# Moving the activation's negative part from VectorE to ScalarE in a fused attention and two-layer kernel, with its first and last stages reordered

**Profiler page.** The page is one execution under the profiler, slowest core; times in us unless marked ns, Lnnn a source line. Parts: engine busy times, 40 slices in busy tenths (PEclk is TensorE's granted clock), DMA queues, the critical chain, the costliest instruction groups (busy, mean ns, idle before and its releaser), DMA issues. The chain is left out here.

```text
span 1757.0 us, 30249 instructions
## 1 busy us (share of the span) xinstructions
PE 1733.8 (99%) x10402; PEld 1571.2 (89%) x10402; DVE 1248.8 (71%) x2206; ACT 937.9 (53%) x1749; POOL 531.9 (30%) x530
## 2 busy tenths in 40 slices
PE   8899999999999999999999999999999999999998
PEld 7899999999999999999998878888888888888887
DVE  7866676657766677576646878777777777777775
ACT  4533333333333333333346677777767676767675
POOL 3333332323323332333332323232323232222222
PEclk9999999999999999999999999999999999999999
DMA  9423332324323233232244010100000000101000
GB/s 240 121 75 72 81 83 67 84 60 94 77 66 88 66 88 73 63 89 59 55 134 133 1 48 1 48 1 35 15 25 24 15 33 1 48 0 48 0 25 24
DMA packets 269605, 103.75 MB, mean 59 GB/s; under 512 B 221344, under 2 KB 245920, under 8 KB 269472
## 3 DMA queue, kind: packets, MB, share of 16 engines
q1 hardware_dynamic: 267120, 101.50, 22.1%
q10 hardware_dynamic: 2352, 0.59, 0.2%
HBM read 69.90 MB, written 32.15 MB: 58 GB/s over the span
## 5 line engine op out<-in xcount | busy, mean ns | idle before, releaser
L1230 POOL TENSOR_TENSOR ga_lo<-g_a,ga_hi 128x288 fp32r<-128x288 f32 x256 | 216.4, 845 | 606.5 <-ACT ga_hi L743 606.5
L1239 POOL TENSOR_TENSOR gb_lo<-g_b,gb_hi 128x512 fp32r<-128x512 f32 x144 | 189.5, 1316 | 537.4 <-ACT gb_hi L786 537.4
L542 PE MATMUL hid<-xa_hi,w_hi 128*128 128x288 f32 x960 | 287.9, 300 | 0.4 <-DVE g_a L1035 0.4
L737 ACT ACTIVATE e_a<-e_a 128x288 f32<-128x288 f32 x256 | 113.5, 444 | 322.5 <-DVE e_a L1027 322.0
L542 PE MATMUL hid<-xa_hi,w_lo 128*128 128x288 f32 x960 | 283.1, 295 | 0.0
L542 PE MATMUL hid<-xa_lo,w_hi 128*128 128x288 f32 x960 | 282.7, 294 | 0.0
L570 PE MATMUL acc<-ga_hi,w_hi 128*128 128x288 f32 x1024 | 280.1, 295 | 0.0
L571 PE MATMUL acc<-ga_hi,w_lo 128*128 128x288 f32 x1024 | 279.9, 295 | 0.0
L607 PE MATMUL acc<-w_hi,gb_hi 128*128 128x512 f32 x576 | 229.5, 398 | 4.1 <-ACT x_sb L751 2.5
L592 PE MATMUL hid<-xb_hi,w_lo 128*128 128x512 f32 x576 | 227.4, 395 | 0.0
L592 PE MATMUL hid<-xb_lo,w_hi 128*128 128x512 f32 x576 | 227.2, 394 | 0.0
(11 more groups left out here) (134 smaller groups left out, 3408.0 us busy)
## 6 DMA issues: line engine op xcount, KB each, us to landing
p_t<-prob_t SPq DMA_DIRECT2D x135, 96.0 KB, 2.1
pt_lo<-p_t SPq DMA_DIRECT2D x45, 288.0 KB, 2.8
x_t<-x_sb SPq DMA_DIRECT2D x64, 144.0 KB, 1.8
xb_lo<-x_t SPq DMA_DIRECT2D x9, 1024.0 KB, 5.0
out<-out_sb SPq DMA_DIRECT2D x36, 256.0 KB, 2.0
q_raw<-in_q SPq DMA_DIRECT2D x240, 36.0 KB, 1.9
kv_raw<-in_k SPq DMA_DIRECT2D x32, 256.0 KB, 4.8
kv_raw<-in_v SPq DMA_DIRECT2D x64, 128.0 KB, 6.5
```

The costliest lines, as they stand in the source:

```text
L542: last = mm(hid[f % 2][:, 0:UN], w[:, f, c * P:(c + 1) * P], x[half][:, c, :], start=(n == 0), stop=(n == 3 * KT - 1))
L737: nc.scalar.activation(e_a[:, f % 2, :], e_a[:, f % 2, :], ACT.Exp).then_inc(exp_done, 1)
L1230: nc.gpsimd.tensor_tensor(ga_lo[:, f % 2, :], g_a[:, f % 2, :], ga_hi[:, f % 2, :].bitcast(F32), ALU.subtract).then_inc(ga_lo_done, 1)
L1239: nc.gpsimd.tensor_tensor(gb_lo[f // 2 % 2][:, f % 2, :], g_b[:, f % 2, :], gb_hi[f // 2 % 2][:, f % 2, :].bitcast(F32), ALU.subtract).the ...
```

**Starting point.**

- time before, median of 3 runs: 1757.72 us (1754.59 to 1759.08)
- the profiled execution's own time: 1758.73 us
- its span in the profile: 1757.0 us
- PE busy: 1733.8 us, 99% of the span
- DVE busy: 1248.8 us, 71%
- ACT busy: 937.9 us, 53%
- POOL busy: 531.9 us, 30%
- mean granted clock of TensorE: 0.996

**Reference program.**

```python
k_p = k.reshape(B, H, Sp, 8, D).mean(axis=3)
v_p = v.reshape(B, H, Sp, 8, D).mean(axis=3)
scores = (1 / sqrt(D)) * q @ k_p^T
attn = exp(scores - max(scores)); attn = attn / (sum(attn) + 1e-09)
x = (attn @ v_p) -> (4608, 512)

h = x @ w1_in
g = where(h > 0.0, h, exp(minimum(h, 0.0)) - 1.0)
x2 = g @ w1_out

h = x2 @ w2_in
P = a[0] + a[1] * h + a[2] * h2 + a[3] * h3        # h2 = h*h, h3 = h2*h
Q = 1.0 + abs(b[0]) * abs(h) + abs(b[1]) * h2
out = (P / (Q + 1e-06)) @ w2_out
```

**Modification.**

- In all steps of the first layer ScalarE makes the negative part itself: it reads the PSUM tile, writes Relu(-h), and then Exp of minus that, which is exp(min(h, 0)). `elu_min` is gone from VectorE.
- In the prologue the first unit's q is issued from SyncE between k and v, instead of from ScalarE's queue; the last rows of v are loaded once instead of three times and are spread to three groups of partitions by the matmul that sums them (`ident3`, which GpSimd writes); the sums of the values come ahead of the first turn of the probabilities, with 20 idle transposes before them (`BUSY_SOFTMAX`); values come ahead of probabilities on ScalarE and VectorE too; the weights are loaded in another order beside q.
- In the first pair the loads and sums of k and v pieces have other steps, and in the first unit's steps 8 to 11 the split of a weight comes last.
- At the change of layers the last eviction of the first layer comes ahead of the second slice's logarithm and exponential, and five of the second layer's weight splits are spread over ten steps instead of five.
- The last slice of the last tile is done in two halves of 256 tokens (`up_b_last`, `down_b_last`, `part`), and its four accumulators are evicted as each is complete, by ScalarE and VectorE in turn, and stored from two queues.

```diff
@@ -62,14 +62,15 @@
 KV_LOAD = [(0, 0), (0, 0), (0, 4), (0, 7), (0, 7), (0, 10), (0, 10), (0, 13), (0, 14), (1, 0), (1, 4)]
-KV_POOL0 = [(0, 8), (0, 9), (0, 10), (0, 12), (0, 13), (1, 0), (1, 1), (1, 3), (1, 4), (1, 6), (1, 7)]
-KV_LOAD0 = [(0, 4), (0, 5), (0, 9), (0, 10), (0, 11), (0, 13), (0, 14), (1, 1), (1, 2), (1, 4), (1, 5)]
+KV_POOL0 = [(0, 6), (0, 7), (0, 9), (0, 10), (0, 12), (1, 0), (1, 1), (1, 3), (1, 4), (1, 6), (1, 7)]
+KV_LOAD0 = [(0, 3), (0, 4), (0, 7), (0, 8), (0, 10), (0, 11), (0, 13), (1, 1), (1, 2), (1, 4), (1, 5)]
 SC_STEPS = [-1, 2, 5]
 Q_STEPS = [7, 9, 10, 11]
 DEN_ONE = 1.0 + 1e-6
 LN_SCALE = 2.0 ** -32
 X_STEPS = [4, 6, 8, 10]
 BUSY_START = 36
+BUSY_SOFTMAX = 20
 BUSY_BETWEEN = 8
@@ -284,6 +289,18 @@
         return b * 32 + (16 * half + f)
+
+    NS = NTB * NF
+    LAST = NS - 1
+
+    def part(t):
+
+        if isinstance(t, int) and t >= LAST:
+            return slice((t - LAST) * (TB // 2), (t - LAST + 1) * (TB // 2))
+        return slice(0, TB)
+
+    def hid_b(t, f):
+        return hid[(f + (3 if isinstance(t, int) and t > LAST else 2)) % 4]
     block = nc.Block()
@@ -319,7 +336,7 @@
                     src = v_heads[one, 4 * g:4 * g + 4, SMAIN:SP, :].rearrange("b h s n -> (b h) s n")
-                    for c in range(3):
+                    for c in range(copies):
                         sp.dma_start(dst[c * TR:(c + 1) * TR, :], src).then_inc(landed, 16)
@@ -399,14 +416,19 @@
             for j in range(NPIECE):
-                load_piece(0, j, kv_raw0[:, j, :], kv0_in[j])
-            for c in range(PRE_W):
+                if j == NC:
+                    for r in range(NAT):
+                        sp.dma_start(q_raw0[0:AT, r, :].rearrange("t (h d) -> t h d", d=D),
+                                     q[0, :, r * AT:(r + 1) * AT, :].rearrange("h t d -> t h d")
+                                     ).then_inc(q0_in[r], 16)
+                load_piece(0, j, kv_raw0[:, j, :], kv0_in[j], copies=1)
+            for c in range(PRE_W - 1):
                 load_w(c)
-                if c > 0:
-                    load_q(0, 1, (c - 1) // 2, (c - 1) % 2)
+            for c in range(4):
+                load_q(0, 1, c // 2, c % 2)
             sp.dma_start(coef[:, 0:4], coef_a.partition_broadcast(P)).then_inc(coef_in, 16)
             sp.dma_start(coef[:, 4:6], coef_b.partition_broadcast(P)).then_inc(coef_in, 16)
-            for c in range(PRE_W, NF):
+            for c in range(PRE_W - 1, NF):
                 load_w(c)
@@ -445,8 +467,9 @@
             tile(NTB - 1, 0)
-            for i in range(4):
-                store_out(NTB - 1, i)
+            for n, i in enumerate((1, 3)):
+                sp.wait_ge(out_last, n + 1)
+                sp.dma_start(out_rows[4 * (NTB - 1) + i], out_sb[:, i, :]).then_inc(out_out[i], 16)
             for i in range(4):
@@ -475,12 +498,13 @@
                 last.then_inc(qt_psum, 1)
-            def pool_values0(c0, c1, rows, col):
-
+            def pool_values0(c0, c1, spread, col):
+
+                rows, out_rows = spread.shape
                 for j in range(c0, c1):
-                    pe.wait_ge(kv0_in[NC + j], KV_INC[NC + j])
+                    pe.wait_ge(kv0_in[NC + j], 32 if j < KT else 16)
                 for e in range(POOL):
-                    last = mm(v_psum[0:rows, col:col + (c1 - c0) * D], ident[0:rows, 0:rows],
+                    last = mm(v_psum[0:out_rows, col:col + (c1 - c0) * D], spread,
                               kv_raw0[0:rows, NC + c0:NC + c1, e * D:(e + 1) * D],
@@ -611,6 +635,34 @@
                 last.then_inc(acc_b, 1)
+
+            def up_b_last(par):
+
+                f = NF - 1
+                for t in (LAST, LAST + 1):
+                    pe.wait_ge(m_done, t - 3)
+                    cs = part(t)
+                    n = 0
+                    for c in range(KT):
+                        for w, x in ((w_hi, xb_hi), (w_lo, xb_hi), (w_hi, xb_lo)):
+                            last = mm(hid_b(t, f)[:, cs], w[:, f, c * P:(c + 1) * P], x[par][:, c, cs],
+                                      start=(n == 0), stop=(n == 3 * KT - 1))
+                            n += 1
+                    last.then_inc(hb_psum, 1)
+
+            def down_b_last():
+
+                f = NF - 1
+                for h in range(2):
+                    pe.wait_ge(gb_hi_done, LAST + h + 1)
+                    for i in (2 * h, 2 * h + 1):
+                        g = gb_hi[f // 2 % 2][:, f % 2, i * P:(i + 1) * P]
+                        mm(acc[i][:], g, w_hi[:, f, DM:], start=False, stop=False)
+                        mm(acc[i][:], g, w_lo[:, f, DM:], start=False, stop=False)
+                    pe.wait_ge(gb_lo_done, LAST + h + 1)
+                    for i in (2 * h, 2 * h + 1):
+                        mm(acc[i][:], gb_lo[f // 2 % 2][:, f % 2, i * P:(i + 1) * P], w_hi[:, f, DM:],
+                           start=False, stop=True).then_inc(acc_last, 1)
             def unit(b, half):
@@ -652,9 +705,10 @@
                 scores(-1, 1, i)
-            pool_values0(0, KT, P, 0)
+            keep_busy(BUSY_SOFTMAX)
+            pool_values0(0, KT, ident[:], 0)
+            pool_values0(KT, NPT, ident3[0:TR, :], KT * D)
             prob_transpose0(0)
-            pool_values0(KT, NPT, AT, KT * D)
             keep_busy(BUSY_BETWEEN)
@@ -673,11 +727,16 @@
                 for f in range(NF):
-                    if f + LAGB < NF:
+                    if last and f + LAGB == NF - 1:
+                        up_b_last(par)
+                    elif f + LAGB < NF:
                         up_b(j, par, f + LAGB, j * NF + (f + LAGB), first=first)
                     elif not last:
                         up_b(j + 1, 1 - par, f + LAGB - NF, j * NF + (f + LAGB))
-                    down_b(j, f, j * NF + f, first=first)
+                    if last and f == NF - 1:
+                        down_b_last()
+                    else:
+                        down_b(j, f, j * NF + f, first=first)
             tile(0, 0)
@@ -733,8 +792,11 @@
             def exponent(t, f):
-                act.wait_ge(min_done, t + 1)
-                nc.scalar.activation(e_a[:, f % 2, :], e_a[:, f % 2, :], ACT.Exp).then_inc(exp_done, 1)
+                act.wait_ge(ha_psum, t + 1)
+                nc.scalar.activation(e_a[:, f % 2, :], hid[f % 2][:, 0:UN], ACT.Relu, scale=-1.0
+                                     ).then_inc(relu_done, 1)
+                act.wait_ge(relu_done, t + 1)
+                nc.scalar.activation(e_a[:, f % 2, :], e_a[:, f % 2, :], ACT.Exp, scale=-1.0).then_inc(exp_done, 1)
             def g_hi(t, f):
@@ -802,10 +868,9 @@
                             gb_split_hi(0, 0)
+                            x2_evict(PAIRS, 0)
                         seed_ln(f + ELAG - NF, f + ELAG - NF)
                         seed_exp(f + ELAG - NF, f + ELAG - NF)
-                        if f == NF - 1:
-                            x2_evict(PAIRS, 0)
                     else:
@@ -832,17 +897,13 @@
                             xb_split_hi(0, X_STEPS.index(f))
-            for r in range(NAT):
-                act.dma_start(q_raw0[0:AT, r, :].rearrange("t (h d) -> t h d", d=D),
-                              q[0, :, r * AT:(r + 1) * AT, :].rearrange("h t d -> t h d")
-                              ).then_inc(q0_in[r], 16)
             nc.scalar.preload_act_table_set("natural_log_exp_and_others")
             keys_out(-1)
             for i in range(NAT):
                 att_exponent(-1, 1, i)
             split_w_hi(0)
+            values_hi(-1)
             prob_hi(-1, 1, 0)
-            values_hi(-1)
             prob_hi(-1, 1, 1)
@@ -878,17 +939,24 @@
                     t = j * NF + (f + ELAG)
-                    if not (last and f >= NF - ELAG):
-                        read_b(t, f + ELAG)
-                    if not (last and f > NF - ELAG):
-                        gb_split_hi(t - 1, f + ELAG - 1)
+                    if last and f == NF - 1 - ELAG:
+                        read_b(LAST, NF - 1)
+                        gb_split_hi(LAST - 1, NF - 2)
+                        read_b(LAST + 1, NF - 1)
+                        for n in (LAST, LAST + 1):
+                            seed_ln(n, NF - 1)
+                            seed_exp(n, NF - 1)
+                        for n in (LAST, LAST + 1):
+                            gb_split_hi(n, NF - 1)
+                        break
+                    read_b(t, f + ELAG)
+                    gb_split_hi(t - 1, f + ELAG - 1)
                     if f == 0 and not first:
                         out_evict(j - 1)
-                    if not (last and f >= NF - ELAG):
-                        seed_ln(t, f + ELAG)
-                        seed_exp(t, f + ELAG)
-                    if first and f < WREST:
-                        split_w_hi(2 * NF - WREST + f)
+                    seed_ln(t, f + ELAG)
+                    seed_exp(t, f + ELAG)
```

(87 more changed lines are left out.)

**Outcome.** About level: a run takes 0.39% less time than it did.

The kernel after takes 1749.90 us (median of 8 runs, 1748.96 to 1752.49) against 1758.12 us (median of 8 runs, 1754.59 to 1760.06) for the kernel before: a ratio of 0.9961, 95% interval 0.9952 to 0.9970, which is 6.9 us (5.3 to 8.4). The medians differ by 8.2 us. The profiled execution has a span of 1749.3 us, 7.7 less than before.

A forecast was written before the change was run, and what follows sets the result against it. The prediction took TensorE to bound the kernel nearly everywhere. Its terms, 8 (first unit) + 3.5 (change of layers) + 1.4 (end) + 0.6 (start), summed to 13.5 us less, giving 1744 us, range 1739 to 1751.

The forecast's parts named there:

- First unit: First activation unit: taking out VectorE's minimum recovers TensorE's idle time and low-clock loss, 8 of 8.6 us.
- 10 us more room: First unit: VectorE saves 5.1 us of work and most of 5.5 us waiting, so the probabilities' low part is early.
- Change of layers: Between the layers: accumulator copies go ahead of two activations, removing TensorE's 2.5 us idle and 1.7 us clock loss; 3.5 us.
- Start: Kernel start, reordered around loads: 0.6 us gained, uncertain by 2 us either way.
- end: Kernel end: one eviction, on VectorE, behind the last matmul instead of four in a row (2.06 us); 1.4 us gained.
- The other units gain nothing: Units outside the named places: no gain, since TensorE hardly waits in them.
- The strongest way to the other side: Each unit's first step: ScalarE holds TensorE up 1.5 us in 15 units, kernel takes 1766 us; slower 0.03.

The follow-up runs named there:

- three other kernels with the same first unit: Kernel after with, in turn, the weight splits in consecutive steps (1743.78 us), the eviction put back (1750.19), the splits on both engines in the same steps (1748.56).
- the move alone: Kernel before with only the negative part moved from VectorE to ScalarE in all sixteen units: 1752.90 us.
- the reordering alone: Kernel after with the minimum back on VectorE in all sixteen units and all reordering kept: 1761.33 us.

**Why the prediction was right in direction and about twice too large.**

The forecast was 1744 us, 13.5 us faster, with a range of 1739 to 1751. Measured were 1749.90 us and, by the ratio 0.9961, 6.9 us (8.2 by medians). Faster was right. The main cause of the gain is the one that was named: in the first unit VectorE is TensorE's limit, and the gain there comes from taking its minimum out. With the minimum put back and all else kept, the kernel takes 1761.33 us, 11.4 us more. The step that failed is the change of layers: the sum had a gain of 3.5 us there, and that stretch became 3.9 us longer, because the spread of five weight splits, which the sum put at nothing, costs 4.45 us in it. That the range held the time, near its upper edge, is luck: no doubt about this step was named.

The stages below are compared in one profiled execution of each kernel.

- First unit, forecast 8 us: right in mechanism, measured 5.7 between the first up matmul and the first eviction, and 7.4 to 7.7 in three other kernels with the same first unit. The lost part is a new wait. The fifth weight block is now loaded behind sixteen q loads; ScalarE, whose order has that block's split ahead of the first activation, stood 5.3 us, and TensorE 3.5 (1.6 to 1.8 in the three others). With the load order alone put back this wait is gone, the stretch is 9.2 us shorter than before, and the kernel takes 1747.56 us. I listed the new order in the change and never asked when that block would land.
- The prediction gave VectorE 10 us more room in the first unit, and let the probabilities' low part, for which TensorE had waited 4.0 us, be early by it. Freed time is not room everywhere in an in-order queue. With the move alone the kernel takes 1752.90 us, 4.6 us under before, and TensorE still waits 4.3 us for that low part and then runs 6 us at granted clock 0.50: VectorE idled 2.72 us ahead of it for a piece of k still in transfer. With the reordering as well that wait is gone. No run separates its two parts there, the loads and sums at earlier steps and the weight splits put last in steps 8 to 11. The reordering alone does not gain in this stretch either: it takes 73.1 us with the reordering alone, 69.4 with the move alone, 66.5 with both and 72.2 before.
- Change of layers, forecast 3.5 us gained: this is the step that failed. The wait of 2.5 us and the stretch at clock 0.83 did go, and yet the stretch from the head of the last unit to the first output eviction grew by 3.9 us, so the term was wrong by 7.4. Two things are in it. With the spread of the splits undone the stretch is 0.6 us shorter than before: 4.5 of the 7.4 us are the spread's, and 2.9 are what the earlier eviction did not bring.
- The larger is the spread of five weight splits over ten steps, which I had noted in the change and priced at nothing. With it alone undone the kernel takes 1743.78 us, 6.1 us less, and that stretch is 4.45 us shorter. In the first tile a step of the ScalarE and VectorE chain takes 5.0 us and TensorE's 5.6, so there are 0.6 us of slack a step. VectorE's split in a step without ScalarE's pushes the denominator behind the start of GpSimd's remainder, where it takes 1.78 us instead of 0.74, so the step takes 7.17 us, in all five. In consecutive steps both engines split at once; three of the five then take 6.14 us, while the last two take 8.3 us (GpSimd is also at work on the next input) and 7.2 (ScalarE has no split left there). The ten steps together take 63.9 us spread and 59.5 us consecutive.
- The smaller is the eviction that was moved ahead. With it put back to its old place the kernel takes 1750.19 us, 0.3 more, and the stretch is 0.3 us longer: the wait of 2.5 us had let ScalarE and VectorE get ahead, and without it TensorE caught up with them later, for 3.5 us more of waits for gb_hi. With the eviction put back TensorE also ran at granted clock 0.50 for 5 us in the second tile, which took 2.6 us longer; gains elsewhere, which that edit does not touch, hid this. So the eviction's worth next to the spread splits is between 0.3 and 2.9 us. Without the spread, the stretch and the second tile take 239.5 us with the eviction moved, and 240.1 in the kernel with the move to ScalarE alone, which has it in its old place: 0.6 us, not 3.5.
- Start, forecast 0.6 and measured 1.3 us; end, forecast 1.4 and measured 1.5: from the last matmul to the end it is now 3.6 us instead of 5.1. No run takes these two apart.
- "The other units gain nothing": the stretch of the steady units is 1.45 us shorter, with the move alone too (788.08 against 789.53 us), and 1.0 longer with the move alone undone. Small, and the move's.
- The strongest way to the other side, ScalarE holding TensorE up at each unit's start: no such wait exists in the trace after; with eviction, negative part, exponential and rounding it had room.

What stays open: seven tiles take 1.5 us less after than before, though their code did not change in the steady part. Six of them take 536.96 us before and with the move alone, 535.67 after, and 534.40 with the splits consecutive, and also with the eviction put back or the splits in the same steps, with no wait in any. No run here explains it. It makes up 1.3 us of the 6.1 us that undoing the spread gave; the 4.45 us of the stretch do not contain it.

**What to carry to other kernels.**

Where several engines run a chain with a few tenths of a microsecond of slack in each step, extra work is priced by what it makes the next instruction meet, and not by its own time alone (here a split of 1.13 us made a step 2.17 us longer): look at which steps it shares with others, and whether VectorE then starts behind GpSimd. Taking away a wait of the bounding engine gains only what the engines that feed it can keep up with; ask who had used that wait to get ahead. And for each transfer that a diff moves back in a queue, find the first instruction in order that stands on it, even one that is there long before its result is needed.

**What the runs showed of the hardware.**

- A VectorE operation on two SBUF operands (128x512, 0.74 us) takes 1.78 us when GpSimd's two-operand subtraction (128x512, 1.30 us by itself) has started 0.3 us before it, in the kernel after at 957.84 us; when VectorE starts 0.08 us before GpSimd it takes 0.74 us, and GpSimd 1.83, in the kernel before at 966.53 us.
- Sixteen small q loads kept SyncE's queue for 9.25 us, and the weight block issued behind them from 30.3 us on was there for ScalarE at 36.3 us, with the DMA engines as good as fully busy from 34 us on.
- TensorE's granted clock fell to 0.50 behind the wait of 4.0 us in the first unit (4.3 with the move alone) and stood at 1.00 after the one of 3.5 us in the kernel after.
- The same wait did not always have the same clock behind it. After 2.5 us for the accumulators' copy it fell to 0.50 in the kernel before and with the eviction put back (0.83 over 10 us), and stood at 1.00 with the move alone. After 3.0 us for the first output eviction it stood at 1.00 in the kernel after and was 0.50 from 1041 to 1046 us with the eviction put back.
